# Causal masking of attention scores: a VectorE product with a mask, or a ScalarE copy and a GpSimd select

### Which function is being tuned?

```python
# q, k, v, a_re, a_im: (4, 8, 768, 48); a is first cut back to a magnitude of at most 0.999
for t in range(S):
    S_re, S_im = a_re*S_re - a_im*S_im, a_re*S_im + a_im*S_re
    S_re += outer(k[:, :, t], v[:, :, t])
    y[:, :, t] = einsum('bhd,bhde->bhe', q[:, :, t], S_re)
x = y.transpose(0, 2, 1, 3).reshape(B*S, H*D)    # 3072 x 384
x = moe(x)                                       # best of 8 experts, w1 384x1024, relu, w2 1024x384
x = moe2(x)                                      # best two of 8 noisy gates, summed
```

### What was edited?

VectorE's product with the mask and the mask itself are gone. ScalarE copies the scores of each half from PSUM to P (a new semaphore s_pc), and GpSimd then sets the part of P above the diagonal to zero in place, with one select for each half. TensorE may overwrite a bank of scores after the copy; it uses P after the select, as before. In each step ScalarE's copies stand ahead of its evacuation of Y, and GpSimd's selects ahead of its product with the decay (`diagonal`). L numbers are those of the kernel before.

```diff
--- before.py
+++ after.py
@@ -79,7 +79,6 @@
 
         g_row = scan_t[:, :, :, :, :].rearrange("p a b c d -> p (a b c d)").rearrange("p (a b) -> p a b", a=4)
         ident = sb("ident", [128, 128])
-        mask = sb("mask", [C, C])
         sgn = sb("sgn", [W2, 1])
         GT_room = sb("GT", [128, 4, 128])
         GT = GT_room[0:W2]
@@ -139,6 +138,7 @@
         s_z = sem("s_z")
         s_s = sem("s_s")
         s_p = sem("s_p")
+        s_pc = sem("s_pc")
         s_yf = sem("s_yf")
         s_wz = sem("s_wz")
         s_padz = sem("s_padz")
@@ -344,14 +344,10 @@
         def _(g):
             g.memset(wg[:], 0.0).then_inc(s_wz, 1)
             g.memset(ident[:], 0.0).then_inc(s_init, 1)
-            g.memset(mask[:], 1.0).then_inc(s_init, 1)
             g.memset(sgn[:], 1.0).then_inc(s_init, 1)
-            g.wait_ge(s_init, 3)
+            g.wait_ge(s_init, 2)
             g.affine_select(out=ident[:], in_=ident[:], compare_op=ALU.not_equal, fill=1.0, base=0,
                             pattern=[[-1, 128]], channel_multiplier=1).then_inc(s_const, 1)
-
-            g.affine_select(out=mask[:], in_=mask[:], compare_op=ALU.is_ge, fill=0.0, base=0,
-                            pattern=[[1, C]], channel_multiplier=-1).then_inc(s_const, 1)
 
             g.affine_select(out=sgn[:], in_=sgn[:], compare_op=ALU.is_ge, fill=-1.0, base=D - 1,
                             pattern=[[0, 1]], channel_multiplier=-1).then_inc(s_const, 1)
@@ -361,6 +357,13 @@
                 t1, t2 = nt[kk % 2]
                 g.wait_ge(s_sq, 2 * (kk + 1))
                 g.tensor_tensor(t1, t1, t2, ALU.add).then_inc(s_add, 1)
+
+            def masked_scores(u, n):
+                step = u * STEPS + n
+                for hf in range(2):
+                    g.wait_ge(s_pc, 2 * step + hf + 1)
+                    g.affine_select(out=P[:, hf], in_=P[:, hf], compare_op=ALU.is_ge, fill=0.0, base=0,
+                                    pattern=[[0, HG], [1, C]], channel_multiplier=-1).then_inc(s_p, 1)
 
             def diagonal(u, n):
 
@@ -396,7 +399,10 @@
                         g.wait_ge(s_ks[gm % 2], 16 * (gm // 2))
                     g.wait_ge(s_sc, gm + 1)
                     stage_slice(g, K, 1, gm, m, s_stk)
+                masked_scores(u, 0)
                 for n in range(STEPS):
+                    if n + 1 < STEPS:
+                        masked_scores(u, n + 1)
                     if n < STATE_STEPS:
                         diagonal(u, n)
                     if u + 1 < NU:
@@ -473,9 +479,21 @@
                     act.activation(L[:, (u * UB + bl) * NC + c, :], T[ring % BANKS][0:C, 0:NE], ACT.Copy).then_inc(s_tf, 1)
                     ring += 1
 
+                def scores_copied(n):
+                    g = u * STEPS + n
+                    for hf in range(2):
+                        act.wait_ge(s_s, 2 * g + hf + 1)
+                        if g:
+                            act.wait_ge(s_y, g)
+                        act.activation(P[:, hf], SC[hf][0:C, 0:HG * C].rearrange("p (h t) -> p h t", h=HG),
+                                       ACT.Copy).then_inc(s_pc, 1)
+
                 act.wait_ge(s_z0, u + 1)
+                scores_copied(0)
                 for n in range(STEPS):
                     g = u * STEPS + n
+                    if n + 1 < STEPS:
+                        scores_copied(n + 1)
                     act.wait_ge(s_y, g + 1)
                     for o in range(2):
                         at = slice(ODD * o, ODD * o + D)
@@ -561,7 +579,7 @@
                 dve.tensor_tensor(gb, pr, hi, ALU.mult).then_inc(s_dve, 1)
                 link += 1
                 dve.wait_ge(s_dve, link)
-                dve.wait_ge(s_const, 3)
+                dve.wait_ge(s_const, 2)
                 dve.tensor_tensor(gd, gd, ga, ALU.add)
                 dve.tensor_tensor(gx, gx, gb, ALU.subtract).then_inc(s_dve, 1)
                 link += 1
@@ -574,15 +592,6 @@
                     dve.memset(buf, 0.0)
                 dve.memset(Z_all[:], 0.0).then_inc(s_z0, 1)
 
-                def masked_scores(n):
-                    g = u * STEPS + n
-                    for hf in range(2):
-                        dve.wait_ge(s_s, 2 * g + hf + 1)
-                        if g:
-                            dve.wait_ge(s_y, g)
-                        dve.tensor_tensor(P[:, hf], SC[hf][0:C, 0:HG * C].rearrange("p (h t) -> p h t", h=HG),
-                                          mask[:].unsqueeze(1).to_broadcast([C, HG, C]), ALU.mult).then_inc(s_p, 1)
-
                 def sum_state(n):
 
                     g, (c, bl) = u * STEPS + n, chunk_of(n)
@@ -606,10 +615,7 @@
                     dve.wait_ge(s_zd, states(u, n))
                     dve.tensor_tensor(Z[:, bl], Zd, Zt, ALU.add).then_inc(s_z, 1)
 
-                masked_scores(0)
                 for n in range(STEPS):
-                    if n + 1 < STEPS:
-                        masked_scores(n + 1)
                     if n < STATE_STEPS:
                         sum_state(n)
                     if u + 1 < NU:
@@ -624,7 +630,7 @@
         @block.tensor
         def _(pe):
             ring = 0
-            pe.wait_ge(s_const, 3)
+            pe.wait_ge(s_const, 2)
 
             def bank():
 
@@ -659,7 +665,7 @@
                     g = u * STEPS + n
                     for hf in range(2):
                         if g:
-                            pe.wait_ge(s_p, 2 * g - 1 + hf)
+                            pe.wait_ge(s_pc, 2 * g - 1 + hf)
                         for i in range(HG):
                             col = column(n, hf * HG + i)
                             last = pe.matmul(SC[hf][0:C, i * C:(i + 1) * C], KT_all[:, col, :], QT_all[:, col, :],
```

### What did one profiled run look like?

The page is one execution under the profiler, slowest core; times in us unless marked ns, Lnnn a source line. Parts: engine busy times, 40 slices in busy tenths (PEclk is TensorE's granted clock), DMA queues, the critical chain, the costliest instruction groups (busy, mean ns, idle before and its releaser), DMA issues. The chain is left out here.

```text
span 1570.9 us, 26466 instructions
## 1 busy us (share of the span) xinstructions
PE 1204.2 (77%) x7793; PEld 1087.8 (69%) x7794; DVE 788.3 (50%) x1332; ACT 451.6 (29%) x851; POOL 459.8 (29%) x425
## 2 busy tenths in 40 slices
PE   0004777746778458999999952599999999999997
PEld 0003677734677357899999951488888888899996
DVE  8989699988323564422222237852442425332221
ACT  3007432137112512233322314122222222222221
POOL 2008521039001112323222210142433424333332
PEclk9999678767768758999999985699999999999998
DMA  9001483212574503111110116123234131311110
GB/s 309 16 0 76 143 264 76 69 38 91 174 207 104 164 6 97 35 35 37 33 35 31 55 42 212 39 61 130 66 133 136 60 131 56 126 62 56 52 45 1
DMA packets 106854, 137.55 MB, mean 88 GB/s; under 512 B 60678, under 2 KB 82909, under 8 KB 106288
## 3 DMA queue, kind: packets, MB, share of 16 engines
q1 hardware_dynamic: 91280, 98.98, 20.4%
q0 software_dynamic: 15520, 37.89, 7.6%
HBM read 100.66 MB, written 35.78 MB: 87 GB/s over the span
## 5 line engine op out<-in xcount | busy, mean ns | idle before, releaser
L1037 PE MATMUL G<-WH,hH 128*128 x688 | 240.6, 350 | 10.2 <-DVE hL L1392 10.2
L1021 PE MATMUL G<-WH,xH 128*128 x516 | 216.2, 419 | 27.6 <-DVE xL L1385 10.5
L1037 PE MATMUL G<-WLr,hH 128*128 x688 | 233.3, 339 | 0.0
L1037 PE MATMUL G<-WH,hL 128*128 x688 | 233.2, 339 | 0.0
L1021 PE MATMUL G<-WLr,xH 128*128 x516 | 207.4, 402 | 0.0
L1021 PE MATMUL G<-WH,xL 128*128 x516 | 207.2, 402 | 0.0
L1126 ACT ACTIVATE hH<-TH 128x512 fp32r<-128x512 f32 x172 | 93.5, 596 | 355.5 <-PE TH L1046 355.5
L1131 ACT ACTIVATE room<-G 128x512 f32<-128x512 f32 x172 | 103.0, 599 | 293.1 <-PE G L1021 293.1
L1385 DVE TENSOR_TENSOR xL<-TX,xH 128x384 fp32r<-128x384 f32 x86 | 47.9, 557 | 260.2 <-ACT xH L1121 258.6
L953 POOL DMA_INDIRECT xg<-x,idx x86 | 107.4, 1249 | 225.8 <-PE TX L1008 113.9
L1037 PEld LDWEIGHTS G<-WH,hH 128*128 128x128 f32 x688 | 129.7, 189 | 12.1 <-issue 12.0
(11 more groups left out here) (238 smaller groups left out, 2084.2 us busy)
## 6 DMA issues: line engine op xcount, KB each, us to landing
WL<-in_moe_w_dram SPq DMA_DIRECT2D x26, 1536.0 KB, 6.7
k_scaled<-stage SPq DMA_DIRECT2D x32, 288.0 KB, 2.1
KN<-k_scaled SPq DMA_DIRECT2D x28, 288.0 KB, 3.8
WL<-in_a_re_dram SPq DMA_DIRECT2D x16, 288.0 KB, 4.7
WL<-in_a_im_dram SPq DMA_DIRECT2D x16, 288.0 KB, 5.6
WL<-in_q_dram SPq DMA_DIRECT2D x2, 2304.0 KB, 12.1
WL<-in_k_dram SPq DMA_DIRECT2D x2, 2304.0 KB, 15.0
V<-in_v_dram SPq DMA_DIRECT2D x32, 144.0 KB, 3.7
```

The lines of the kernel that those rows point to most:

```text
L1021: m = pe.matmul(G1[j][:], x[:, k * 128:(k + 1) * 128], w[:, bass.ds(slot, 1), at], start=(n == 0), stop=(n == 3 * KD - 1))
L1037: m = pe.matmul(G2[:, 0:DM], x[:, k * 128:(k + 1) * 128], w[:, bass.ds(slot, 1), at], start=(n == 0), stop=(n == 3 * KF - 1))
```

### How long did it take before?

| | us |
|---|---|
| time, median of 3 (lowest to highest) | 1573.84 (1572.46 to 1577.17) |
| the profiled execution's own time | 1572.83 |
| its span | 1570.9 |
| TensorE matmuls busy | 1204.2 (77%) |
| VectorE busy | 788.3 (50%) |
| ScalarE busy | 451.6 (29%) |
| GpSimd busy | 459.8 (29%) |
| VectorE's mask products (64) | 178.2 to 523.5, 0.546 each |

### What did the forecast say?

VectorE was taken to bound the first stretch of attention steps. Some 7 us off its seven later steps and 4 us off the earlier eight made 11 us, 1573.8 to 1563 us, range 1557 to 1571.

### Did it help?

New time over old: 0.9976, so close to no change.

| | before | after |
|---|---|---|
| time, median of 20 runs each, us | 1575.74 (1571.55 to 1579.95) | 1572.14 (1567.06 to 1576.02) |
| span of the profiled execution | 1570.9 | 1565.1 |
| end of the decay links of the second unit (start of the copies to `g_row`) | 334.9 | 330.8 |
| last step's mask product or copy begins | 523.5 | 519.4 |
| VectorE's first sum of states to the end of the links | 151.4 | 147.0 |

The ratio is 0.9976 with a 95% interval of 0.9966 to 0.9987: a small gain, clear of the noise. In the two traces the first stretch of steps ends 4.1 us earlier (334.9 to 330.8). The second stretch gives nothing more: its last masking begins 4.1 us earlier, and the stage behind attention only 2.8 us earlier (529.9 to 527.1). The two spans differ by 5.8 us; the other 3.0 us arise behind attention, where the change touches nothing, and lie within what single executions differ by.

What follows compares the result with a forecast made beforehand.

Steps and rivals of the forecast that it cites:

- the starting point: Whole kernel before the change: the forecast took 1573.8 us and subtracted its gain from that.
- where it acts: Attention: VectorE bounds the first stretch (busy 38.5 of 40 us), not the second (15.7 of 47, TensorE 41.5).
- the longer chain stays hidden: Second stretch: copies and selects fill P by 487.9 to 489.7, before outputs at 490.7; the stretch stays within 1 us.
- The select over four heads: GpSimd's select of 384 columns in each masking: estimated between 0.26 and 1.0 us, from 0.255 us for 96 columns.
- The strongest case for a slower kernel: Attention: selects of 2 us delay P, each of 32 steps grows by about 1 us, 1590 us; chance of slower 0.06.
- I count nearly all of it, 7 us: First stretch, seven later steps with decay links only: nearly all of 1.1 us a step comes off, 7 us.
- 4 us for the early steps: First stretch, earlier eight steps: TensorE, loads of K, ScalarE and GpSimd take up part, leaving 4 us of gain.
- 1.1 us for a pair of products: First stretch: a step of about 9 us could lose 1.1 us of VectorE's masked products, 0.546 us each.

### Why the prediction named the right place and three times the gain

The prediction expected 11 us from the first of the two stretches of attention steps, the one where VectorE also prepares the next unit's decays. Measured were 3.6 us for the kernel (ratio 0.9976, 0.9966 to 0.9987), at 1572.1 us instead of 1563 and just outside its range of 1557 to 1571. Of these 9.1 us, 1.9 lie in the starting point (1573.8 us by three runs, 1575.7 by 20) and 7.2 in the gain.

**Main cause.** Two halves of the mask product took 0.93 us of VectorE's time in a step, so the change takes 13.0 us out of the 14 steps of that stretch, and two things of similar size hand back most of it. GpSimd's selects read SBUF while VectorE runs instructions with two SBUF inputs, which wait meanwhile; leaving the select out made the stretch another 4.7 us shorter (147.0 to 142.3 us), and VectorE's busy time in it 4.6 us. And in the early steps VectorE now arrives before TensorE's state matmul, held by loads of K and V: its waits there grew by 3.9 us (7.6 to 11.5), and with a single load of K for the whole kernel by 1.2 (2.9 to 4.1). Together 13.0 - 4.7 - 3.9 = 4.4 us, and 4.4 us is what the stretch lost (151.4 to 147.0); the early waits differ by some 1.5 us between single traces, so the account is no finer than that. With the select and the repeated loads of K both gone, taking the products off VectorE is worth 10.0 us in the stretch.

**Right: where it acts.** VectorE bounds the first stretch and not the second. The end of the first unit's decay links (VectorE's chain that prepares the decays of the second) moved from 334.9 to 330.8 us, and the last step's masking from 523.5 to 519.4, so the second stretch gained nothing. The prediction set VectorE against TensorE there; the steps in fact go by the loads of K. With one load for the whole kernel they took 5.4 us instead of 7.1 or more, before and after the change.

**Right, but for the last step: the longer chain stays hidden.** It was argued that two copies and two selects would fill P, the masked scores, before the next outputs. In a step of the second stretch the outputs ended at 487.7 us and P was complete at 489.4, while the state's matmul alone ran to 490.9. The select over four heads took 0.525 us in the median, inside the 0.26 to 1.0 estimated from one of 96 columns. The strongest case for a slower kernel, selects of 2 us, didn't come: the longest took 1.125. In the last step no state's matmul follows to hide the chain, and its outputs start 1.9 us after those before instead of 1.3. By the two traces the stage behind attention starts 2.8 us earlier and not 4.1: 1.3 us lost, where the prediction allowed 1.

**Wrong, and the step that failed: "I count nearly all of it, 7 us" for the later steps.** The prediction let each of seven steps with decay links alone lose the full 1.1 us of its products, and gave the selects on GpSimd no cost for VectorE. A step with seven links went from 11.05 to 10.47 us, 0.58 less and not 1.1, and the whole part behind the early steps gained 3.0 us. The prediction treated GpSimd as an engine with idle time to give away. In one step the two selects stretched a multiply from 0.35 to 0.67 us and a subtraction from 0.26 to 0.46. With the selects left out, or with memsets of 0.37 us in their place, which read nothing, the step took 10.0 us. So without the selects nearly all of the 1.1 us would have come, 1.05. The warning was in the trace of before: the single GpSimd product of each step (0.89 us) already had one of VectorE's multiplies beside it at 1.00 us instead of 0.35.

**Wrong: 4 us for the early steps.** It was said that TensorE, the loads of K and the work of ScalarE and GpSimd would take up part. They took up more: the first eight steps gained 1.4 us in all, 72.5 to 71.1. Their eight pairs of products are 7.4 us; VectorE's waits grew by 3.9, and the selects took some 2 us here as well (with the select left out these steps took 68.8 us). With one load of K for the whole kernel, VectorE's wait behind the first sum fell from 8.6 to 1.3 us and the change was worth 7.6 us to the whole kernel instead of 3.6. The direction was right and the size wrong.

**Wrong: 1.1 us for a pair of products.** Two instructions of 0.546 us overlap. From the start of the pair to the start of the next instruction it was 0.93 us (296.65 to 297.58). Over 14 pairs that alone is 2.2 us less to be won.

**Not explained.** The spans of the two profiled executions differ by 5.8 us and the medians by 3.6; 2.8 us of the 5.8 are there when attention ends. The other 3.0 us arise behind it (1041.0 to 1038.0 us for the same instructions, at a mean granted clock of 0.93 in both), and what makes them isn't shown. Single executions of either kernel differ by more (8 us from the fastest to the slowest). And that large loads issued just ahead of V make it late in the early steps is read from the order of issue; no run took them away.

### What carries over to other kernels?

An idle GpSimd isn't free help for a VectorE that is the bound: what counts is what the GpSimd instruction reads and which VectorE instructions it will meet. Look in the trace of before for the same VectorE form at two durations, and see what GpSimd did beside the long one. Work taken off a bounding engine is worth at most the gap to the next thing it waits for; measure it from the start of one instruction to the start of the next, step by step, and not as a sum of durations. An engine that is busy for most of a stretch needn't set its pace either: look for the loop that goes round once a step, here sum, load of K, matmul, sum.

### What did the runs show of the hardware?

- A VectorE multiply of two SBUF operands (128x192 fp32) took 0.35 us alone and 0.67 us beside a select of GpSimd; a subtraction (128x96) took 0.26 us alone, 0.46 beside a select and 0.78 beside a GpSimd product.
- VectorE's products and sums with one operand in PSUM weren't longer beside a select (1.01 us for the pair, 0.54 for the sum).
- GpSimd memsets of 96x336 (0.374 us) beside the same VectorE instructions cost nothing: steps of 10.0 us with and without them.
- The waiting goes both ways: two selects took 1.00 us together in many steps and 1.72 us in one where VectorE updated Z beside them (all operands 96x384 in SBUF; the update took 0.76 us instead of 0.55).
- Two VectorE instructions that don't wait for each other overlap: two mask products of 0.546 us each took 0.93 us from the start of the first to the start of the next instruction.
